# Making some weight low parts of the second layer one block earlier

**Profiler page.** How to read it: one execution, slowest core, us unless ns; L and a number is a source line. 1 busy time by engine, 2 the same in 40 slices (tenths; PEclk the granted TensorE clock), 3 DMA queues, 4 the chain that set the end, 5 groups by cost and what they waited for, 6 DMA issues and landing times.

```text
span 1085.2 us, 18358 instructions
## 1 busy us (share of the span) xinstructions
PE 1042.7 (96%) x5760; PEld 838.0 (77%) x5760; DVE 851.2 (78%) x1287; ACT 711.3 (66%) x1351; POOL 514.5 (47%) x562
## 2 busy tenths in 40 slices
PE   6879999898999999999999999999899999999998
PEld 5657777776777787888878888866788888888886
DVE  5789888796788887867769588799588789588783
ACT  5665566493656567666677577596477697577763
POOL 5767886008776700589701755202655304655000
PEclk9899999999999999999999999999999999999999
DMA  9936887965867879576776433565433675433663
GB/s 324 312 113 219 245 252 225 287 192 169 281 210 247 269 221 279 159 246 203 239 258 210 156 100 97 183 214 163 155 115 95 219 223 178 156 98 113 194 213 102
DMA packets 191534, 215.16 MB, mean 198 GB/s; under 512 B 19152, under 2 KB 166608, under 8 KB 191440
## 3 DMA queue, kind: packets, MB, share of 16 engines
q1 hardware_dynamic: 191440, 213.99, 63.5%
HBM read 167.78 MB, written 46.14 MB: 197 GB/s over the span
## 4 chain that ended last, share of the span: by engine, by line
PE 77%; DVE 7%; POOL 5%; DMA 4%; SPq 2%; ACT 2%; issue 2%; ACTq 0%; DVEq 0%
PE ps L751 24%; PE ps L753 23%; PE ps L752 23%; POOL wr L1010 3%; PE ps L710 2%; DVE hl L1473 2%; PE ps L733 2%; DMA wraw<-w_scr 1%; DMA qk_sb<-in_qk 1%; PE ps L722 1%; DVE wr L1393 1%; DVE xraw L970 1%; SPq L565 1%; DVE s L1462 1%; POOL prob L984 1%
## 5 line engine op out<-in xcount | busy, mean ns | idle before, releaser
L1010 POOL TENSOR_TENSOR wr<-wraw,wr 128x256 fp32r<-128x256 f32 x380 | 361.0, 978 | 449.5 <-ACT wr L1132 448.0
L1473 DVE TENSOR_TENSOR hl<-s,hl 128x512 fp32r<-128x512 f32 x336 | 234.3, 712 | 65.7 <-ACT hl L1206 64.8
L751 PE MATMUL ps<-xs,wr 128*128 128x512 f32 x672 | 271.1, 403 | 12.1 <-POOL wr L1010 5.5
L751 PE MATMUL ps<-hl,wr 128*128 128x512 f32 x672 | 267.1, 398 | 8.7 <-DVE hl L1473 6.8
L752 PE MATMUL ps<-hl,wr 128*128 128x512 f32 x676 | 265.0, 392 | 0.0
L753 PE MATMUL ps<-xs,wr 128*128 128x512 f32 x672 | 264.1, 393 | 0.0
L753 PE MATMUL ps<-hl,wr 128*128 128x512 f32 x672 | 263.1, 392 | 0.0
L752 PE MATMUL ps<-xs,wr 128*128 128x512 f32 x664 | 260.1, 392 | 0.0
L1132 ACT CAST wr<-wraw 128x512 fp32r<-128x512 f32 (+1 forms) x354 | 206.1, 595 | 74.4 <-DMA wraw<-w_scr 52.4
L1206 ACT CAST hl<-s 128x512 fp32r<-128x512 f32 x336 | 201.3, 621 | 42.0 <-PE ps L753 39.1
L751 PEld LDWEIGHTS ps<-hl,wr 128*128 128x128 f32 x672 | 126.9, 189 | 47.5 <-issue 21.4
(11 more groups left out here) (76 smaller groups left out, 1126.2 us busy)
## 6 DMA issues: line engine op xcount, KB each, us to landing
wraw<-w_scr SPq DMA_DIRECT2D x384, 128.0 KB, 2.7
wraw<-in_w SPq DMA_DIRECT2D x288, 128.0 KB, 2.4
wr<-l_scr SPq DMA_DIRECT2D x192, 128.0 KB, 2.9
quarter<-in_w SPq DMA_DIRECT2D x36, 512.0 KB, 4.4
w_scr<-quarter SPq DMA_DIRECT2D x32, 512.0 KB, 4.3
l_scr<-wr SPq DMA_DIRECT2D x96, 128.0 KB, 2.3
wqk<-in_qk SPq DMA_DIRECT2D x32, 320.0 KB, 3.1
wv<-in_v SPq DMA_DIRECT2D x32, 192.0 KB, 3.6
```

The costliest lines, as they stand in the source:

```text
L751: pe.matmul(ps, w_hi, x_hi_, start=first, stop=False, skip_group_check=True)
L1010: pool.tensor_tensor(wr[:, n % WR, LO, :], wraw[:, n % WR, LO, :], wr[:, n % WR, HI, :].bitcast(F32), ALU.subtract).then_inc(w_lo, 1)
L1473: dve.tensor_tensor(hl[:, m % HR, LO, :], src[:, :], hl[:, m % HR, HI, :].bitcast(F32), ALU.subtract).then_inc(g_lo, 1)
```

**Old kernel.**

| what | us |
|---|---|
| median of three runs | 1086.12 |
| the profiled execution: its time, its span | 1087.4, 1085.2 |
| TensorE (PE) busy | 1042.7 (96%) |
| VectorE (DVE) busy | 851.2 (78%) |
| ScalarE (ACT) busy | 711.3 (66%) |
| GpSimd (POOL) busy | 514.5 (47%) |

**Computes.**

```python
def _moe_ref(x, w_in, w_out):
    h = x @ w_in                     # 512 -> 2048
    g = h - np.tanh(h)
    return (g @ w_out).astype(np.float32)

def _moe2_ref(x, w_in, w_out, alpha):
    h = x @ w_in
    g = np.maximum(h, 0.0) + alpha * np.minimum(h, 0.0)
    return (g @ w_out).astype(np.float32)

x = attention(q, k, v, mem_k, mem_v)
x = _moe_ref(x, moe_w_in, moe_w_out)
return _moe2_ref(x, moe2_w_in, moe2_w_out, moe2_alpha)
```

**Modification.** The low parts of the second layer's output units i = 3, 5, 6, 7 are no longer made unit by unit by VectorE in block 3. In block 2, after GpSimd has made the four sums of a p, ScalarE copies all four to fp32r in a buffer `low_sums` (two of them, laid over the output staging tile `yst`), VectorE subtracts, and one store of 512 KB writes the four low parts to l_scr. Block 3 loads these low parts as blocks 4 and 5 do. The units i = 2 and 4 stay with VectorE in block 3. The load of a later job waits for VectorE's subtract from the same buffer, and the first output copy of block 2 waits for the stores out of `low_sums`. Some semaphores of the attention windows are merged with others of the same use.

```diff
+LOW_AT = {**SUM, 2: 4, 4: 5}
 def low_by(n):
     kind, b, _, i = UNIT_AT[n]
-    return POOL_LOW if kind == "h" or i == 1 else DVE_LOW if b % NB == 0 else STORED
+    return POOL_LOW if kind == "h" or i == 1 else DVE_LOW if b % NB == 0 and not (b == NB and i in SUM) else STORED
...
+SPLIT = 3 * PB
+SPLIT_LAG = 20
+def split_stored_after(b, k):
+    s = job_after(b, k - SPLIT_LAG) if b == NB - 1 and k >= SPLIT_LAG else None
+    return s
...
+        low_sums = [nc.alloc_sbuf_tensor_at(f"low_sums_{j}", [128, 4, WU], F32R, offset=base + YST + 4 * j * WU * 4)
+                    for j in range(2)]
...
             def load_job(s):
...
+                if s - 2 >= SPLIT:
+                    sp.wait_ge(split_lo, s - 2 - SPLIT + 1)
                 sp.dma_start(quarters[n][:, :, :], w[s, :, :, :]).then_inc(job_in[n], 16)
...
+            def store_split(s):
+                j = s - SPLIT
+                sp.wait_ge(split_lo, j + 1)
+                sp.dma_start(l_scr[1, j, 0:4, :, :].rearrange("t p c -> p t c"), low_sums[j % 2][:, :, :].bitcast(F32))\
+                    .then_inc(split_stored[j % 2], 16)
...
             def beside(b, k):
...
+                s = split_stored_after(b, k)
+                if s is not None:
+                    store_split(s)
...
             def load_unit(n):
...
-                    if b % NB == 1:
+                    if b == NB:
+                        sp.wait_ge(split_stored[p % 2], 16 * (p // 2 + 1))
+                    elif b % NB == 1 and low_by(m) == DVE_LOW:
                         sp.wait_ge(lo_stored[m % WR], 16 * slot_count(m))
...
+            def split_high(j):
+                s = SPLIT + j
+                n, _ = job_slot(s)
+                act.wait_ge(job_sum, 4 * (s + 1))
+                if j >= 2:
+                    act.wait_ge(split_stored[j % 2], 16 * (j // 2))
+                else:
+                    for rt in TILES:
+                        act.wait_ge(y_stored[rt], 16 * (NB - 1))
+                act.copy(low_sums[j % 2][:, :, :], quarters[n][:, :, :]).then_inc(split_hi, 1)
...
             def take_y(b, dp, i):
...
+                if b == NB - 1 and i == 1:
+                    for n in range(2):
+                        act.wait_ge(split_stored[n], 16 * PB // 2)
...
                     weights_high(n + 2)
+                    if b == NB - 1 and p >= 1:
+                        split_high(p - 1)
...
                         weights_high(MADE["y", b, p, i] + 4)
+                        if b == NB - 1 and (i, p) == (2, 0):
+                            split_high(PB - 1)
...
+            def split_low(j):
+                n, _ = job_slot(SPLIT + j)
+                dve.wait_ge(split_hi, j + 1)
+                dve.tensor_tensor(low_sums[j % 2][:, :, :], quarters[n][:, :, :], low_sums[j % 2][:, :, :].bitcast(F32),
+                                  ALU.subtract).then_inc(split_lo, 1)
...
                     windows(b, k + 3)
+                    if b == NB - 1 and p >= 1:
+                        split_low(p - 1)
...
                         weights_low(MADE["y", b, p, i] + 3)
+                        if b == NB - 1 and (i, p) == (2, 1):
+                            split_low(PB - 1)
```

More of the change, by code:

```diff
@@ L297, in build @@
         P += HR * 2 * N * 4
+        YST = P
         yst = sb("yst", P, [128, KT, 2, N])
@@ L375, in build @@
         w_masked = sem("w_masked")
-        w_max = sem("w_max")
         w_shifted = sem("w_shifted")
-        w_exp = sem("w_exp")
-        w_sum = sem("w_sum")
-        w_rcp = sem("w_rcp")
         w_prob = sem("w_prob")
@@ L397, in build @@
         job_stored = [sem(f"job_stored{n}") for n in range(JOBS0 + 1)]
+        split_hi = sem("split_hi")
+        split_lo = sem("split_lo")
+        split_stored = [sem(f"split_stored{n}") for n in range(2)]
         w_in = [sem(f"w_in{s}") for s in range(WR)]
@@ L531, in load_unit @@
                     m = MADE[kind, b // NB * NB, p, i] - 1
-                    if b % NB == 1:
+                    if b == NB:
+                        sp.wait_ge(split_stored[p % 2], 16 * (p // 2 + 1))
+                    elif b % NB == 1 and low_by(m) == DVE_LOW:
                         sp.wait_ge(lo_stored[m % WR], 16 * slot_count(m))
-                    sp.dma_start(wr[:, n % WR, LO, :].bitcast(F32), l_scr[b // NB, p, i - 1, :, :])\
+                    sp.dma_start(wr[:, n % WR, LO, :].bitcast(F32), l_scr[b // NB, p, LOW_AT[i], :, :])\
                         .then_inc(lo_in[n % WR], 16)
@@ L543, in store_low @@
                 sp.wait_ge(v_lo, HIGH_DVE[n])
-                sp.dma_start(l_scr[b // NB, p, i - 1, :, :], wr[:, n % WR, LO, :].bitcast(F32))\
+                sp.dma_start(l_scr[b // NB, p, LOW_AT[i], :, :], wr[:, n % WR, LO, :].bitcast(F32))\
                     .then_inc(lo_stored[n % WR], 16)
@@ L987, in window_divide @@
             def window_divide(v):
-                pool.wait_ge(w_rcp, v + 1)
+                pool.wait_ge(rcp_ready, BU + v + 1)
                 p = wprob[:, v % 3, :, :]
@@ L1094, in window_exp @@
                 p = wprob[:, v % 3, :, :]
-                act.activation(p, p, ACT.Exp).then_inc(w_exp, 1)
+                act.activation(p, p, ACT.Exp).then_inc(exp_ready, 1)
             def window_take_probT(b, v):
@@ L1365, in window_max @@
                 dve.wait_ge(w_masked, v + 1)
-                dve.reduce_max(nmax[:, v % PR, 0:PAIRS], p, AX.X).then_inc(w_max, 1)
-                dve.wait_ge(w_max, v + 1)
+                dve.reduce_max(nmax[:, v % PR, 0:PAIRS], p, AX.X).then_inc(max_ready, 1)
+                dve.wait_ge(max_ready, BU + v + 1)
                 dve.tensor_tensor(p, p, nmax[:, v % PR, 0:PAIRS].unsqueeze(2).to_broadcast([128, PAIRS, KEYS]),
@@ L1371, in window_sum @@
             def window_sum(v):
[L1372 to L1375, removed]
+                dve.wait_ge(exp_ready, BU + v + 1)
+                dve.reduce_sum(rows[:, v % PR, 0:PAIRS], wprobe[:, v % 3, :, :], AX.X).then_inc(sum_ready, 1)
+                dve.wait_ge(sum_ready, BU + v + 1)
+                dve.reciprocal(prcp[:, v % PR, 0:PAIRS], rows[:, v % PR, 0:PAIRS]).then_inc(rcp_ready, 1)
             def windows(b, k):
@@ L1631 @@
     w_scr = nc.dram_tensor("w_scr", (JOBS, 4, 128, WU), F32, kind="Internal").ap()
-    l_scr = nc.dram_tensor("l_scr", (2, PB, NP, 128, WU), F32, kind="Internal").ap()
+    l_scr = nc.dram_tensor("l_scr", (2, PB, len(LOW_AT), 128, WU), F32, kind="Internal").ap()
     build(nc, *args, out, x_scr, y_scr, w_scr, l_scr)
```

**Forecast.** The prediction took TensorE to bound the kernel nearly everywhere, but VectorE in block 3's second product. Its terms, -8.5 us in block 3 and +1.5 us in block 2, sum to -7 us: 1079.2 us, between 1075 and 1085.5 us.

**Outcome.** About level: a run takes 0.47% more time than it did.

The change makes the kernel slower: 1090.99 us (median of 20 runs, 1087.56 to 1098.51) against 1085.96 us before (20 runs), a ratio of 1.0047 with a 95% interval of 1.0033 to 1.0061. The profiled execution is the longest of the 20 (1098.5 us, span 1096.4), so a second one was profiled as well (1092.3 us, span 1090.2); where the two traces differ, both numbers are given.

What follows compares the result with a forecast made beforehand.

Steps and rivals of the forecast that it cites:

- VectorE set the pace in block 3: Block 3's second product: VectorE full, TensorE held up; taking about 16 subtracts (10.9 us) off VectorE gives 8.5 us back.
- 10.3 us: Blocks 3 and 4 together: their time beyond two blocks like block 2, all taken as lost in block 3.
- the four subtracts that it left in block 3: Block 3: the four or so lows of i = 4, some 2.6 us, still fall where VectorE is full.
- Eight copies and eight subtracts: Block 2's first product: ScalarE copies and VectorE subtracts enter where both have room; TensorE expected not to notice.
- The last store, behind the load of x: End of block 2's first product: first output copy waits for this 512 KB store, TensorE for the copy; 1.5 us lost.
- The strongest way to the other side: Block 2: late last store, plus mutual waits over 1 us each for eight steps; about 1092 us; slower had chance 0.08.
- a last store that lands some 5 us later: Block 2, behind the load of the next tile's x: part of the slower case of about 1092 us.

**Why the prediction was wrong.**

The prediction was 1079.2 us (1075 to 1085.5); the kernel takes 1090.99 us. **The main cause is waits that the new work brought into block 2.** The copy of the sums and the subtract stand ahead of work that TensorE needs, and SyncE, which issues every load, stands still for the subtract; both stretch block 2's first product from 68.0 us to 74.1 and 76.6 us in two traces. The load of the next x then comes late as well, and 4.1 to 4.2 us more are lost before the first output copy. Behind that wait of TensorE (5.2 us, 1.1 before) the granted clock is 0.50 (1.2 GHz) for some microseconds, and 1.8 and 2.7 us more are lost up to the block's close. In all block 2 takes 11.9 and 15.5 us more, where the prediction had 1.5. With both orders altered (the copy, the subtract and SyncE's transfers at other places in their programs) and the work unchanged, the first product took 68.00 us again. With the load of x also put ahead of the last store of sums, and the last of the eight steps left to block 3, the kernel took 1080.44 us, 0.9940 (0.9916 to 0.9964) of the time before.

- *VectorE set the pace in block 3, and taking about 16 subtracts off it gives 8.5 us.* Right in mechanism, a little high in size. There are exactly 16 subtracts fewer, TensorE gets through 46 matmuls in 10 us there instead of 37, and block 3 takes 157.4 and 158.0 us instead of 165.4: 7.4 to 7.9 us. The prediction's own terms, 10.3 us less the four subtracts that it left in block 3 (4 x 0.684 = 2.7 us; it wrote 2.6), would have given 7.6 us.
- *Eight copies and eight subtracts enter block 2's first product, where both engines have room, and TensorE won't notice.* This is the step that failed, by 6.1 and 8.6 us in the two traces. The room was there (before, VectorE was busy for 48.4 and ScalarE for 44.7 of 68 us of this product), but room in a busy share is room only where the engine would have waited anyway. ScalarE's copy (1.04 us) stood between two gates (its tanh on a quarter of a step), and the subtract (1.73 us) in front of the sum that releases the next gate; behind that gate, in ScalarE's program, stands the copy of a partial sum (u2) for which TensorE waited 6.5 us (4.0 us in the second trace). With the copy where ScalarE waited 1.04 us before, the subtract after the gated sum, and SyncE's order altered too, the same work cost this product nothing. The Trainium skill, "Perfetto Trace Analysis", section "Tensor Engine Instruction (MATMUL, LD_WEIGHTS)", says that the queues of VectorE and ScalarE are strictly first in, first out. These traces agree, with up to 2.5 us of ScalarE's wait in front of the gate and the copy of u2 behind it.
- *What the prediction left out of its sum: SyncE's waits.* The store of the low parts and the next job's load wait for the subtract, and all weight loads stand behind them in one program. SyncE stood 25.3 us in six waits there in the change. When the copy and the subtract alone were put later, it stood up to 8.7 us at a time, five of the seven steps grew from 9.52 to between 13.8 and 15.4 us, and the kernel to 1118.44 us; part of that is the clock, at 0.50 (1.2 GHz) for several microseconds behind TensorE's longer waits. When SyncE's order alone was altered, the first product came down to 72.4 us only. Either repair alone leaves the other wait; the two repairs together leave none in this product. The Trainium skill, "DMA: Bandwidth & Descriptors", section "Anatomy of one DMA — SWDGE (gpsimd) path", which describes transfers issued by GpSimd, says that DMA engines don't wait for semaphores and that any such wait happens on the issuing sequencer, before the transfer is handed on. SyncE's rows agree for its own transfers: 25.3 us of waits in front of a store.
- *The last store, behind the load of x, costs 1.5 us.* Right for what it named: without it the stretch to the first output copy was 1.2 to 1.3 us shorter. Mis-sized as the whole of that stretch, which grew by 4.1 to 4.2 us. The rest is the load of x, which starts 12.0 to 12.3 us after the first product's last copy instead of 9.6, since SyncE is late. In every run the first output copy follows that load by 12.1 to 12.6 us without the last store and by 13.6 to 15.4 us with it, whether the load comes 9.6 or 20.2 us after the first product.
- *The strongest way to the other side was that GpSimd, ScalarE and the job loads wait on each other in every step, over 1 us each, for about 1092 us.* That is close to what came (1090.99 us), with VectorE and SyncE as the chief links of the ring rather than GpSimd; its other half, a last store that lands some 5 us later, shows as 1.2 to 1.3 us. It had a chance of 0.08. The order of the programs around the new instructions gave reason for more: the diff puts a wait for VectorE into SyncE's program 20 weight loads after the job, and each weight load is itself held until TensorE frees a slot of the ring of 14, so SyncE reaches the store soon after TensorE has freed that slot. In the trace it was there up to 4.9 us before the subtract was done.

The sum, from the second trace of the change: block 2 +11.9 us, block 3 -7.9 us, together +4.0 us; its span is 5.0 us longer than before's, as the medians are. The rest is ahead of block 2: block 1 closes at 462.99 us, 1.1 us later than before. Four traces that run the same instructions up to there close it anywhere from 460.58 to 463.70 us, so it isn't shown that the change has a part in this.

**What to carry to other kernels.**

Work moved to an engine with a low busy share is free only at a place in its program where the engine would have waited anyway; look in the timeline for the idle time in front of each instruction, and for what stands behind it. A store or load that waits on a compute engine holds up every transfer behind it in the same program, so it belongs where its producer is long done, and transfers that start the next stage (here the load of x) belong ahead of it. When a change has gained in one stage and lost in another, cut the trace at the stages' ends first: here a gain of 7.4 to 7.9 us was in the changed kernel all the time.

**What the runs showed of the hardware.**

The same subtract of 128 x 1024 took 1.73 us (median) where it stood in the change and 1.24 us where it stood with both orders altered. In both, GpSimd's additions for the next job ran beside it. One subtract and the addition beside it in the change, then in the run with both orders altered:

```profile
489.52 1.75 DVE L1449 TENSOR_TENSOR low_sums<-quarter,low_sums 128x1024 fp32r<-128x1024 f32 x1
```

```profile
490.15 1.72 POOL L1028 TENSOR_TENSOR quarter<-quarter 128x256 f32<-128x256 f32 x1
```

```profile
496.71 1.21 DVE L1453 TENSOR_TENSOR low_sums<-quarter,low_sums 128x1024 fp32r<-128x1024 f32 x1
```

```profile
496.78 1.74 POOL L1032 TENSOR_TENSOR quarter<-quarter 128x256 f32<-128x256 f32 x1 [0.59 <-DMA quarter<-in_w]
```

The addition took 1.72 and 1.74 us there, and 0.74 us elsewhere in these steps; both times it ended 0.60 us after the subtract. The Trainium skill, "GPSIMD Engine Reference", section "1. Specifications", says that GpSimd shares its SBUF interfaces with VectorE and that instructions of VectorE with two SBUF inputs contend there. The trace agrees, and the two rows of the second pair show more: beside an addition the subtract took only 1.21 us, so the overlap alone doesn't lengthen it. Its length goes with what GpSimd was in the middle of when it began: GpSimd was idle at 496.71 us (1.21 us); its operation had 0.30 us to go at 487.21 us in the same run (1.38 us), and 0.66 us at 489.52 us in the change (1.75 us). All eleven subtracts from 470 to 530 us in the two traces fit this, so it looks as if each of the two engines waits until the other's running operation is done; no run tested it by itself.

The spread was not expected either: the changed kernel's 20 runs cover 11 us and those of the kernel before 7.3 us, but the eight runs with the load of x first only 2.4 us (1079.35 to 1081.78), where eleven runs of the kernel before beside them cover 11.8 us. The cause is open.
